# ScalarE issues the fourth stage's tables of the first half from its own queue

### What is the reference?

```python
# x, v: 1 x 12480 x 128; pos_emb: 12480 x 64; everything float32
h = (relu(pos_emb @ w1) @ w2) * exp(-0.01 * pos)[:, None]
u = x * v
y = irfft(rfft(u, n=2*S) * rfft(h, n=2*S), n=2*S)[:S]      # along the sequence, S = 12480
z = x * y
z = relu(z @ w_in1) ** 2 @ w_out1                          # d_ff = 2048
g = z @ w_in2
return (g * sigmoid(1.702 * g)) @ w_out2
```

### What does the change do?

In the first half SyncE no longer issues tables 4 to 14. ScalarE issues table g + 4 from its own DMA queue, after it has waited for unit g of `step4` to be complete (which frees the table's slot) and before it copies that unit out of PSUM. Tables 0 to 3, the last block, the x and v loads and the second half stay as they were.

```diff
--- before.py
+++ after.py
@@ -491,7 +491,6 @@
                     load_u(1, i)
                     if i == X_SLOTS - 1:
                         sp.dma_start(t4_last[0], inv4[:, JG * TB * TAB:]).then_inc(t4_last_in, 16)
-                load_t4_behind(0, range(RING, JG))
 
                 stage_done(sp, "s4", 0)
                 for s in range(RING):
@@ -653,6 +652,9 @@
                     act.wait_ge(staged, 1)
                     nc.scalar.copy(mlp["in_hi"][0][:, :], mlp["stage"][:, :]).then_inc(x1_hi, 1)
                 act.wait_ge(full[q], used["s4", h][q] + g // RING + 1)
+                if h == 0 and g + RING < JG:
+
+                    load_t4(act, 0, g + RING)
                 keep_xy(nc.scalar.copy, h, g, q).then_inc(free[q], 1)
 
     @block.vector
```

### What did one profiled run look like?

One profiled execution on the slowest core, in us unless ns is written; L12 is line 12 of the kernel. 1 busy time (PEld: TensorE's weight loads), 2 busy tenths in 40 slices (PEclk: granted clock), 3 DMA queues, 4 the chain that ended last, 5 costly groups with the idle time before them and its releaser, 6 DMA issues.

```text
span 1479.5 us, 22465 instructions
## 1 busy us (share of the span) xinstructions
PE 1454.3 (98%) x7980; PEld 1415.7 (96%) x7980; DVE 876.7 (59%) x1119; ACT 1019.0 (69%) x1453; POOL 189.8 (13%) x143
## 2 busy tenths in 40 slices
PE   8999889999999999999999999999999999999998
PEld 6998889989999999999999999999999999999997
DVE  3677505774566666666666666666666666666664
ACT  6655315554587777777777777777777777777775
POOL 5416720352300000000000000000000000000000
PEclk9999958999999999999999999999999999999999
DMA  7214740264200000000000000000000000000000
GB/s 235 68 40 114 197 113 27 64 188 126 74 1 18 18 17 19 22 23 22 17 17 17 17 17 17 17 17 17 17 17 17 17 17 17 17 17 17 6 7 12
DMA packets 35016, 63.73 MB, mean 43 GB/s; under 512 B 4228, under 2 KB 27252, under 8 KB 34724
## 3 DMA queue, kind: packets, MB, share of 16 engines
q1 hardware_dynamic: 34440, 62.69, 14.7%
q10 hardware_dynamic: 540, 0.55, 0.1%
HBM read 50.45 MB, written 6.39 MB: 38 GB/s over the span
## 4 chain that ended last, share of the span: by engine, by line
PE 94%; DMA 2%; POOL 2%; DVE 1%; ACT 1%; SPq 0%; issue 0%; ACTq 0%
PE ps L1036 24%; PE ps L1037 24%; PE ps L1038 24%; PE ps L755 6%; PE ps L800 6%; PE ps L394 4%; PE ps L736 2%; PE ps L765 2%; DMA big<-in_inv 1%; PE ps L729 1%; POOL big L517 1%; DMA big<-in_v_by_channel 1%; DVE act_lo L1024 0%; POOL big L519 0%; PE ps L721 0%; POOL big L520 0%
## 5 line engine op out<-in xcount | busy, mean ns | idle before, releaser
L1024 DVE TENSOR_TENSOR act_lo<-act_f,act_hi 128x832 fp32r<-128x832 f32 x480 | 489.6, 1030 | 124.6 <-ACT act_hi L980 116.3
L1036 PE MATMUL ps<-in_hi,w_hi 128*128 128x416 f32 x960 | 338.5, 353 | 3.8 <-ACT act_hi L980 1.3
L1036 PE MATMUL ps<-act_hi,w_hi 128*128 128x416 f32 x960 | 338.5, 353 | 1.8 <-DVE act_lo L1024 1.8
L1038 PE MATMUL ps<-act_hi,w_lo 128*128 128x416 f32 x960 | 336.5, 351 | 0.0
L1037 PE MATMUL ps<-act_lo,w_hi 128*128 128x416 f32 x960 | 336.5, 351 | 0.0
L1037 PE MATMUL ps<-in_lo,w_hi 128*128 128x416 f32 x960 | 336.2, 350 | 0.0
L1038 PE MATMUL ps<-in_hi,w_lo 128*128 128x416 f32 x960 | 334.6, 349 | 0.0
L1022 DVE CAST act_hi<-act_f 128x832 fp32r<-128x832 f32 x240 | 144.0, 600 | 295.3 <-ACT act_f L975 295.3
L970 ACT ACTIVATE relu<-ps 128x832 f32<-128x832 f32 x240 | 208.4, 868 | 132.5 <-PE ps L1038 128.8
L977 ACT ACTIVATE act_f<-ps 128x832 f32<-128x832 f32 x240 | 207.0, 863 | 105.0 <-PE ps L1038 104.9
L975 ACT ACTIVATE act_f<-relu 128x832 f32<-128x832 f32 x240 | 216.1, 901 | 23.5 <-DVE act_lo L1024 1.5
(11 more groups left out here) (66 smaller groups left out, 1096.2 us busy)
## 6 DMA issues: line engine op xcount, KB each, us to landing
f_ring<-in_fwd SPq DMA_DIRECT2D x52, 240.0 KB, 2.6
big<-in_inv SPq DMA_DIRECT2D x23, 338.0 KB
big<-in_x_by_channel SPq DMA_DIRECT2D x16, 390.0 KB
big<-in_v_by_channel SPq DMA_DIRECT2D x16, 390.0 KB
x_tile<-in_x_by_tile SPq DMA_DIRECT2D x30, 208.0 KB, 2.7
xy_tile<-big SPq DMA_DIRECT2D x60, 104.0 KB, 2.5
out<-yT SPq DMA_DIRECT2D x30, 208.0 KB, 1.9
big<-in_pos_emb SPq DMA_DIRECT2D x40, 78.0 KB
```

Source lines behind the costliest of these rows:

```text
L1024: nc.vector.tensor_tensor(lo[:, :, :], f[:, :, :], hi[:, :, :].bitcast(F32), ALU.subtract)\
L1036: nc.tensor.matmul(to, w_hi[w][:, cols], hi, start=first, stop=False)
L1038: return nc.tensor.matmul(to, w_lo[w][:, cols], hi, start=False, stop=last)
```

### What were the times without the change?

| | |
|---|---|
| time, median of 3 (range) | 1479.15 us (1478.28 to 1480.08) |
| profiled execution, its own time / its span | 1481.32 us / 1479.5 us |
| busy: PE, DVE, ACT, POOL | 98%, 59%, 69%, 13% of the span |
| the chain that ended last | PE 94%, DMA 2%, POOL 2%, DVE 1%, ACT 1% |
| granted TensorE clock | 0.9 or more in all 40 slices but the sixth (0.5) and the seventh (0.8), 185 to 259 us |
| a table of `step4` | 338.0 KB |
| a piece of x, a piece of v | 390.0 KB each |

### What did the forecast say?

The prediction took TensorE's wait and low clock in the fourth stage as the bound, then the shared transfers. 1479.15 - 22.6 (that stage) - 1.5 (next stage's start at full clock) = 1455.0 us, between 1451 and 1467.

### Did it help?

The edit hardly moved the run time (-0.44%).

| | before | changed |
|---|---|---|
| time, median of 6 executions each, taken together | 1479.62 us (1476.66 to 1481.95) | 1473.18 us (1471.46 to 1474.01) |
| span of the profiled execution | 1479.5 us | 1470.9 us |
| mean granted TensorE clock of it | 0.984 | 0.987 |

The ratio is 0.9956, 95% interval 0.9942 to 0.9969: 6.4 us faster, where 24 were forecast. The profiled execution of the kernel before, 1481.32 us, is one of its longer ones, so that the two spans lie 8.6 us apart.

The account below looks back on a forecast made before the run.

Parts of the forecast that it names:

- where the time goes before the change: First half, fourth stage: wait for table 4 costs twice, 7.21 us landing, then 180 matmuls at low clock in 38.70 us.
- no late tables at all: Fourth stage, first half: if nothing waits, the remaining 180 matmuls take 21.1 us from 181.8, to 202.9, against 228.55.
- so I add 3 us of short waits: Fourth stage, first half: allowance for shared transfers, stage end 205.9 instead of 202.9, a gain of 22.6 us.
- The counter-case: Fourth stage: queues share engines, a table over 2 us late, clock falls; stage ends near 217, time 1467 us.
- the transfers are the limit that replaces the late issue: Fourth stage: tables and two pieces of x and v, 5.3 MB at 204 GB/s, take some 26 us from 177.
- folding u has time: Next stage's second part needs the folded u, whose last piece starts at 190.84, long before it is needed.

### Why was the prediction wrong?

The forecast was 1455 us, 24 us faster; the time is 1473.2 us, 6.4 faster, outside the range of 1451 to 1467 us.

**What the main cause is.** In the profiled execution TensorE still stands still once in the fourth stage of the first half, for 2.1 us instead of 8.1, and that is enough for its clock to fall from 2.4 to 1.2 GHz for the rest of the stage. The remaining 164 matmul records then take 34.0 us. In a kernel in which SyncE issues tables 4 to 14 ahead of the last two pieces of x and v TensorE never waits, and 244 records take 27.46 us, 0.1125 us each; at that rate the 164 would take 18.5. That is 15.5 us, and another 2.5 us at the start of the next stage (47.54 us against 45.05) together with the 2.1 us of waiting: 20.1 us of the 20.6 us by which the span exceeds that of the kernel without the wait (1470.9 and 1450.3 us). All six executions of the changed kernel have the low mean clock, 0.986 or 0.987. That the standstill brings it down, and not the transfers, a pair of runs shows: in the kernel without the wait, 1452.3 us, table 6 was issued only when unit 5 was complete. TensorE then stood still for 4.0 us with no x or v in flight, the clock fell, and the kernel took 1473.7 us; with spare matmuls in place of the standstill the clock stayed, and it took 1456.6.

**Right: where the time goes before the change.** The prediction said that the wait for table 4 is paid twice, once as 8 us of idle and once as a stage at half clock. With both gone the kernel takes 1452.3 us, 28 us less. What the forecast worked out for no late tables at all, 0.117 us per matmul record to the end of the stage at 202.9 us, came within 1.5 us of that kernel's 201.42.

**Wrong: "so I add 3 us of short waits", a gain of 22.6 us.** The term was meant to cover the shared transfers. It was a guess: 26 us of transfers from 177 end at 203, just where the stage without waits ends. As a sum of waits it was even too large, 2.1 us were measured. As a price it was wrong, because it assumed that short waits leave the clock alone. The prediction had just worked out that a wait of 8 us costs a stage at half clock, and then put no such price on one of 2. No row that the prediction read shows the stage with a wait of 2 us in it; the assumption had nothing behind it.

**The counter-case was the case.** The prediction had written it down: a table over 2 us late, the clock falls anyway, 1467 us. It should have weighed more, since the forecast itself found the transfers to be at their limit just then (5.3 MB in 26 us). Its size was off too. It had eight units left at the low clock, so the stage would end near 217 us; in fact nine units and the last block were still to be run when the clock fell, and the stage ended at 219.55. And the next stage, which the counter-case gave no cost (1479.15 less the 11.5 us from 228.55 to 217 is 1467.6), took 0.9 us longer than before (47.54 against 46.66 us). 1479.15 less 9.0, plus 0.9 is 1471 us, just under the fastest execution of the changed kernel, 1471.5.

**Right: the transfers are the limit that replaces the late issue.** The prediction did not ask whether ScalarE's queue is needed at all. It isn't: with all transfers on SyncE's queue, in the order of the changed kernel, the time was 1473.4 us, and the wait 2.17 us. The whole gain of the change comes from issuing the tables earlier; ScalarE could be left out of it. What makes a table late is a piece of x and v, 780 KB, that leaves shortly ahead of it. With the last two pieces behind the tables, the kernel took 1452.3 us (ratio to before 0.9810, 0.9794 to 0.9827) from SyncE alone and 1452.0 us with ScalarE issuing the tables.

**Right: folding u has time.** The last two pieces could even leave 17 and 13 us later than before without the next stage waiting for them.

### What carries over to other kernels?

Shortening TensorE's wait from 8.1 to 2.1 us was worth little more than the 6 us; removing it altogether, or filling it, can be worth the clock as well. Of the 28 us to be had here the wait itself was 8 and the clock 20. Before a second queue is used to issue something earlier, ask what is in flight at that moment and which of it isn't urgent: putting two pieces of 780 KB behind the tables, on one queue, took 28 us off, where the earlier issue on a second queue took 6.4. When executions of one program come in two groups, compare the granted clock of each before anything else.

### What did the runs show of the hardware?

- A standstill of 2.10 us, in one execution one of 1.60 us, was enough for the clock to go from 2.4 to 1.2 GHz, and so were two of 1.16 and 0.79 us with a unit of 2 us between them. A kernel with waits of 0.31 and 0.68 us, 15 us apart, kept it. It also differs between executions of one kernel: with one piece of x and v held back, four of ten executions kept the clock (1453 to 1458 us) and six lost it (1472 to 1475 us).
- TensorE was busy and did not get its clock back. It ran 104-column matmuls, each with a weight load, without a gap from 190 to 219 us at 0.50. Some 4 us of 180-column matmuls brought 1.00, in the middle of that stage, and the same 104-column matmuls then held 1.00. So this stage held a clock that it did not raise. Part 1 of the Trainium skill's page "TensorE: Matmul & The Clock Gate" says that idle time brings the lower clock and sustained activity the higher one. The runs agree with the first (0.50 after a standstill of 2.10 us); the second was seen with the 180-column matmuls and not in these 29 us. What sets the two kinds apart no run separated.
- Transfers beside a busy TensorE left the clock at 1.00, at a DMA share of 0.83 to 0.84.
- Two queues share the transfers: table 14 of the fourth stage, issued within 0.01 us of a piece of x on the other queue, held its unit back until 8.0 us later; in front of the same pieces on one queue it was there within 5.2 us.
